# Chunk 0 of q and k is loaded tile by tile, each tile with its own semaphore

**Profiler page.** The page is one execution under the profiler, slowest core; times in us unless marked ns, Lnnn a source line. Parts: engine busy times, 40 slices in busy tenths (PEclk is TensorE's granted clock), DMA queues, the critical chain, the costliest instruction groups (busy, mean ns, idle before and its releaser), DMA issues.

```text
span 1019.7 us, 13197 instructions
## 1 busy us (share of the span) xinstructions
PE 1014.8 (100%) x4608; PEld 858.5 (84%) x4608; DVE 724.4 (71%) x1195; ACT 675.8 (66%) x1189; POOL 31.4 (3%) x38
## 2 busy tenths in 40 slices
PE   9999999999999999999999999999999999999998
PEld 8888888888888888888888888888888888888887
DVE  6999766667667666666558677867777777777665
ACT  7898877777777777777666556555555556555454
POOL 5700000000000000000000000000000000000000
PEclk9999999999999999999999999999999999999999
DMA  9800121140130131125361001002002002000001
GB/s 364 315 21 22 33 81 48 51 137 32 67 137 31 68 121 49 68 77 190 114 210 63 1 25 58 1 1 80 1 1 81 1 1 82 1 1 35 6 0 42
DMA packets 33874, 69.27 MB, mean 68 GB/s; under 512 B 2832, under 2 KB 18704, under 8 KB 33808
## 3 DMA queue, kind: packets, MB, share of 16 engines
q1 hardware_dynamic: 33232, 67.25, 18.9%
q10 hardware_dynamic: 576, 1.18, 0.3%
HBM read 44.56 MB, written 23.86 MB: 67 GB/s over the span
## 4 chain that ended last, share of the span: by engine, by line
PE 99%; DMA 0%; ACT 0%; ACTq 0%; issue 0%
PE psum L537 32%; PE psum L539 32%; PE psum L538 32%; PE psum L544 3%; DMA qk<-in_k 0%; PE psum L589 0%; ACT out_buf L1022 0%; PE psum L600 0%; ACTq L740 0%; PE psum L591 0%
## 5 line engine op out<-in xcount | busy, mean ns | idle before, releaser
L885 ACT ACTIVATE g_hi<-g 128x496 fp32r<-128x496 f32 (+1 forms) x384 | 237.7, 619 | 200.1 <-DVE g L1196 76.3
L1186 DVE TENSOR_TENSOR g_lo<-g,g_hi 128x496 fp32r<-128x496 f32 (+1 forms) x384 | 260.2, 678 | 137.7 <-ACT g_hi L885 135.4
L537 PE MATMUL psum<-g_hi,wout_hi 128*128 128x496 f32 (+1 forms) x768 | 295.4, 385 | 0.0
L539 PE MATMUL psum<-g_hi,wout_lo 128*128 128x496 f32 (+1 forms) x768 | 295.4, 385 | 0.0
L538 PE MATMUL psum<-g_lo,wout_hi 128*128 128x496 f32 (+1 forms) x768 | 295.4, 385 | 0.0
L539 PE MATMUL psum<-xop_hi,win_lo 128*128 128x496 f32 (+1 forms) x672 | 258.5, 385 | 0.0
L537 PE MATMUL psum<-xop_hi,win_hi 128*128 128x496 f32 (+1 forms) x672 | 258.4, 385 | 0.0
L538 PE MATMUL psum<-xop_lo,win_hi 128*128 128x496 f32 (+1 forms) x672 | 258.4, 385 | 0.0
L537 PEld LDWEIGHTS psum<-g_hi,wout_hi 128*128 128x128 f32 x768 | 144.2, 188 | 26.6
L538 PEld LDWEIGHTS psum<-g_lo,wout_hi 128*128 128x128 f32 x768 | 144.2, 188 | 26.5
L539 PEld LDWEIGHTS psum<-g_hi,wout_lo 128*128 128x128 f32 x768 | 144.2, 188 | 26.5
(11 more groups left out here) (105 smaller groups left out, 694.4 us busy)
## 6 DMA issues: line engine op xcount, KB each, us to landing
up_parts<-park_up SPq DMA_DIRECT2D x8, 896.0 KB, 4.3
qk<-in_q SPq DMA_DIRECT2D x15, 384.0 KB, 9.4
qk<-in_k SPq DMA_DIRECT2D x13, 384.0 KB, 10.8
stage_o<-in_w_out SPq DMA_DIRECT2D x16, 256.0 KB, 3.4
down_parts<-park_down SPq DMA_DIRECT2D x8, 512.0 KB, 2.9
raw<-in_vT SPq DMA_DIRECT2D x8, 496.0 KB, 4.8
x_tiles<-out_buf SPq DMA_DIRECT2D x8, 496.0 KB, 2.9
raw<-x_tiles SPq DMA_DIRECT2D x8, 496.0 KB, 4.2
```

The lines of the kernel that those rows point to most:

```text
L537: pe.matmul(out, a_hi, b_hi, start=start and i == 0, stop=False, **more)
L539: last = pe.matmul(out, a_lo, b_hi, start=False, stop=stop and i == len(operands) - 1, **more)
L885: act.activation(g_hi[:, tile, 0:W], g[:, tile, 0:W], ACT.Copy).then_inc(g_hi_made[tile], 1)
L1186: dve.tensor_tensor(g_lo[:, tile, 0:W], g[:, tile, 0:W], g_hi[:, tile, 0:W].bitcast(F32), ALU.subtract).then_inc(g_split[tile], 1)
```

**Old kernel.**

| what | value |
|---|---|
| time, median of 3 runs | 1021.45 us (1021.27 to 1021.47) |
| span of the profiled execution | 1019.7 us |
| TensorE busy | 1014.8 us (100%) |
| VectorE busy | 724.4 us (71%) |
| ScalarE busy | 675.8 us (66%) |
| GpSimd busy | 31.4 us (3%) |
| chain that ended last, PE's share | 99% |
| mean DMA rate over the span | 68 GB/s |

**Reference program.**

```python
def _attn_ref(q, k, v, tau):           # B, N, C = 1, 6016, 256; float32
    qn = q / (np.linalg.norm(q, axis=1, keepdims=True) + 1e-06)
    kn = k / (np.linalg.norm(k, axis=1, keepdims=True) + 1e-06)
    s = kn.transpose(0, 2, 1) @ qn / tau            # 256 x 256, sum over 6016 tokens
    s = s - s.max(-1, keepdims=True)
    a = np.exp(s)
    a /= a.sum(-1, keepdims=True) + 1e-09
    return (v @ a).astype(np.float32)

# then two MLPs over 6016 tokens, w_in 256 x 2048, w_out 2048 x 256
def _moe_ref(x, w_in, w_out):
    r = np.maximum(x @ w_in, 0.0)
    return (r * r) @ w_out

def _moe2_ref(x, w_in, w_out):
    h = x @ w_in
    return np.maximum(0.01 * h, h) @ w_out
```

**Change tried.** Chunk 0 is loaded as three tiles of q (by SyncE) and three of k (by ScalarE), 128 KB each. Each pair of tiles has a semaphore of its own. TensorE and ScalarE wait tile by tile in chunk 0; the waits for the other chunks are placed as before, and slot 0's count is one load lower, since chunk 0 no longer counts on it.

```diff
+        first_loaded = [sem(f"first_loaded{t}") for t in range(QK_TILES)]
...
+        def wait_loaded(engine, c, t):
+            slot, turn = c % QK_SLOTS, c // QK_SLOTS
+            if c == 0:
+                engine.wait_ge(first_loaded[t], 32)
+            elif t == 0:
+                engine.wait_ge(qk_loaded[slot], 32 * (turn if slot == 0 else turn + 1))
...
             sp.dma_start(edge[:, 0, 0, :], q_t[:, 0, :]).then_inc(edge_loaded[0], 16)
-            for c in range(EARLY_CHUNKS):
+            for t in range(QK_TILES):
+                sp.dma_start(qk[:, 0, 0, t, :], q_t[:, EDGES + t, :]).then_inc(first_loaded[t], 16)
+            for c in range(1, EARLY_CHUNKS):
                 sp.dma_start(qk[:, c, 0, :, :], q_t[:, chunk_tokens(c), :]).then_inc(qk_loaded[c], 16)
...
-            def wait_chunk(c):
+            def wait_tile(c, t):
                 if c not in SPLIT_CHUNKS:
-                    pe.wait_ge(qk_loaded[c % QK_SLOTS], 32 * (c // QK_SLOTS + 1))
+                    wait_loaded(pe, c, t)
...
             for c in MAIN_CHUNKS:
-                wait_chunk(c)
                 for t in range(QK_TILES):
+                    wait_tile(c, t)
                     for b in range(CB):
                         last = gram_chunk(b, c, t)
...
             act.dma_start(edge[:, 0, 1, :], k_t[:, 0, :]).then_inc(edge_loaded[0], 16)
-            for c in range(EARLY_CHUNKS):
+            for t in range(QK_TILES):
+                act.dma_start(qk[:, 0, 1, t, :], k_t[:, EDGES + t, :]).then_inc(first_loaded[t], 16)
+            for c in range(1, EARLY_CHUNKS):
                 act.dma_start(qk[:, c, 1, :, :], k_t[:, bass.ds(EDGES + c * QK_TILES, QK_TILES), :]
                               ).then_inc(qk_loaded[c], 16)
...
             for c in range(QK_CHUNKS):
                 slot = c % QK_SLOTS
-                act.wait_ge(qk_loaded[slot], 32 * (c // QK_SLOTS + 1))
+                wait_loaded(act, c, 0)
...
                 for t in range(QK_TILES):
+                    if t > 0:
+                        wait_loaded(act, c, t)
                     square_tile(square_of(c, t), qk[:, slot, :, t, :])
```

More of the change, by code:

```diff
@@ L509, in _ @@
                     wait_used(pool, SPLIT_CHUNKS[SPLIT_PLACES.index(SPLIT_PLACES[n])])
-                pool.wait_ge(qk_loaded[slot], 32 * (c // QK_SLOTS + 1))
+                wait_loaded(pool, c, 0)
                 for t in range(QK_TILES):
```

**After the run.** About level: a run takes 0.13% more time than it did.

| | before | after |
|---|---|---|
| median of 21 runs | 1021.7 us (1021.27 to 1022.42) | 1023.09 us (1022.32 to 1023.83) |
| ratio, 95% interval | | 1.0013 (1.0007 to 1.0019) |
| span of the profiled execution | 1019.7 us | 1020.9 us |
| last matmul starts | 1016.10 us | 1016.89 us |
| chunk 4's first matmul starts | 14.53 us | 15.51 us |

The change makes the kernel slower by 0.13%, about 1.4 us, where 1021.35 us was forecast; the time lies above the forecast's range (1020.4 to 1022.2 us). The profiled executions are 1.2 us apart.

What follows compares the result with a forecast made beforehand. PE, fed by DMA, was taken to bound the start, with the DMA rate setting chunk 4's arrival. PE's -0.94 us at tile 0 and +0.85 us at chunk 4 gave -0.1 us: 1021.35 us, range 1020.4 to 1022.2.

Steps and rivals of the forecast that it cites:

- The bound: At the kernel's start PE is the engine everything follows, fed by DMA, whose rate of 397 to 415 GB/s sets chunk 4's arrival.
- PE's start ahead of it: At chunk 0, tile 0 is there at about 4.4 us, so PE gains nearly the whole 0.94 us at the start.
- The way in which it would end on the other side: Smaller pieces move more slowly and queues lag: chunk 4 and all behind it 0.9 us later, 1022.3 us; no chance given.
- The 3 chances in 100: For the whole kernel, the chance 0.03 that the change makes it slower by over 0.2%.
- "within 0.2%": For the whole kernel, the chance 0.95 that its time stays within 0.2% of before.
- The step that failed: At chunk 4, same bytes in the same order at 397 to 415 GB/s, so PE waits about 0.9 us more there.
- the 9 us that loads wait in the queues: In the DMA queues, chunk loads wait some 9 us, which hides the two extra issues per queue of 0.45 us each.
- its sum: From the start to chunk 4: -0.94 us gained by PE, + 0.85 us waited again at chunk 4, = -0.1 us.
- The reason it gave for a slower DMA: At chunk 0, tile loads are pieces of a third of the size, moved more slowly; chunk 4 0.9 us later.

**Why the forecast was wrong.**

**The main cause.** Chunk 0 in six transfers instead of two makes the DMA slow at the start, where no backlog stands ahead: 303 instead of 407 GB/s between 3.5 and 5.6 us, and 0.25 MB less moved by 8 us, which is 0.6 us at 407 GB/s. The parts of the following loads also land further apart, and a user waits for the last of them. Chunk 1 is used from 9.37 us on, with PE 1.25 us idle before it, and chunk 4 has its last part at 15.45 instead of 14.49 us and its first matmul at 15.51 instead of 14.53 us. From there on PE has hardly a wait until the end, in both kernels, so most of those 0.98 us is carried through the kernel: the last matmul starts 0.79 us later (1016.89 against 1016.10 us). Another 0.4 us of the profiled execution stand behind it. The measured time is 1023.09 against 1021.7 us, 0.13% slower.

**What was right.** The bound was read rightly: the DMA sets when chunk 4 can begin, and PE's start ahead of it is worth nothing. PE did start on tile 0 0.9 us earlier (4.79 instead of 5.69 us), as forecast, and had lost it by chunk 1; in a second profile of the same kernel it was only 0.28 us earlier (5.41 us), because the edge's matmuls before it ran at the lower clock. The way in which it would end on the other side was named too: chunk 4 0.9 us late, 1022.3 us. Chunk 4 was 0.98 us late. That case had no chance of its own and lay just outside the range. The 3 chances in 100 were for more than 0.2% slower, which did not happen; "within 0.2%", given 95, held, but 0.2% of this kernel is 2 us, more than twice the delay that was at stake, so it says little for the reasoning.

**The step that failed: that chunk 4 still arrives at 14.53 us.** The forecast let the DMA keep its 397 to 415 GB/s, with the same bytes in the same order, and took the 9 us that loads wait in the queues as proof that the further transfers are hidden. So its sum had PE lose 0.85 us again at chunk 4; measured are 1.88 us (0.90 us early at tile 0, 0.98 us late at chunk 4). The 9 us is a median over loads of which most stand behind others; chunk 0's own loads, first in the queues, landed 4.2 to 4.5 us after their issue. Every kernel with transfers added at or ahead of chunk 0 showed a slow stretch before 8 us, and with chunk 2 cut in the same way, behind filled queues, chunk 4 was there at 14.48 us.

**The reason it gave for a slower DMA holds at most in part.** It spoke of pieces of a third of the size, which can mean rows of 1 instead of 3 KB, or transfers of 128 instead of 384 KB. It isn't the rows: with chunk 0 in rows of 1 KB but in one transfer each of q and k, chunk 0 arrived 0.33 us later (6.02 against 5.69 us) and chunk 4's matmuls started at 14.76 us, though that kernel's median of 1022.4 us leaves some cost open (0 to 0.17%); with three transfers each, waited for as a whole, chunk 0 arrived 2.00 us later in rows of 1 KB (7.69 us) and 2.05 us later in rows of 3 KB (7.74 us). Nor are small transfers slow in themselves: with all six tiles issued by SyncE the DMA moved them, beside a load of ScalarE, at 356 to 393 GB/s, and the whole transfers behind them at 170 to 197 GB/s. What goes with the loss is that there are more transfers at the start. The Trainium skill's page DMA: Bandwidth & Descriptors, section Why small descriptors are slow (HBM only), charges a packet about 3 cycles beside one for each 32 bytes, which is an estimated 6% for 1 KB against 3 KB rows; by that page, an estimated 0.1 us for chunk 0, a third of the 0.33 us measured and far from the 1 us of the change. The same page's section Rules for kernel authors advises to coalesce many small transfers into one large one; the traces agree for the start of this kernel; at chunk 2 the cut did not delay chunk 4.

**A term that wasn't in the sum: what the tile waits protect.** With chunk 0 in tiles but waited for as a whole the kernel took 1.0034 times the time of before (1.0021 to 1.0047), 3.4 us more and not 1.4. PE then stood for 2.33 us, its granted clock fell to a mean of 0.59 and 0.56 between 8 and 12 us (both levels, 1.2 and 2.4 GHz, occur there), and 36 matmuls took 9.70 instead of 8.04 us. With four matmuls on constants put into that gap they took 8.01 us, and the ratio was 1.0017. So the two halves of the change pull against each other: cutting the loads costs about 3.4 us by itself, using each tile as it comes gives back about 2 of them, by keeping PE at work in the gap.

**The rest, behind the last matmul.** 0.79 of the 1.2 us between the two spans stand before the last matmul; 0.4 us stand behind it (4.0 us from the last matmul to the end, against 3.6 us). The forecast had no term for it. The same 4.0 us are found in the second profile of the change and in the other kernels with two SyncE transfers added, 3.84 us with one added, and 4.2 to 4.3 us with four or five. These tenths count: the time of a run is its span and 1.6 to 1.8 us more in every kernel here, and with chunk 2 in six transfers the last matmul started only 0.07 us later, yet the kernel took 1022.84 us, 0.11% more than before (0.02 to 0.20%). Two more SyncE waits in the kernel before made 3.84 us of the stretch; the 0.24 us are too little to show in its time (1021.55 against 1021.56 us). What makes the stretch longer is not shown.

**What stays open** is what slows the early transfers and spreads the landing of their parts. It isn't the row size (above) and not the activation table's load, which was later in the change (3.11 instead of 2.15 us): with that load back at 2.15 us and the same six transfers the rate was 283 and 265 GB/s from 3.6 to 5.2 us. It isn't a fixed price of each transfer either. Two transfers more than before (tile 0, then the other two together) put chunk 4 at 16.59 us, in the slowest of 11 runs, and made the kernel 0.16% slower; four put it at 15.51 and 15.71 us in two profiles (0.13% and 0.10%), eight at 16.18 us (0.12%). Nor need both queues have small transfers: with only q cut, chunk 0 came at 8.37 us. Nor is it the two queues working at once: with all tiles from SyncE the slow stretch came too, from 6 us on. Four transfers of 8 KB each ahead of an uncut chunk 0 delayed it by 1.45 us, about 0.9 of which were its later issue. Chunk 1's k, too, was issued 0.96 us later in the change (2.62 instead of 1.66 us), and no run has a later issue without further transfers, so the two aren't told apart. Shown is that further transfers at the start do it, and that the same cut behind a backlog does not; why, and why the loss varies between about 1 and 2.3 us at chunk 4, is not.

**What to carry to other kernels.**

Before an early transfer is cut to let its user start sooner, look for the next wait for DMA down the line: if the bytes up to there fill the DMA's time, the early start is worth nothing, and every loss of rate is carried to the end. A DMA rate read from a kernel with few transfers at its start needn't hold once there are more; a backlog of several us protects only the transfers that stand in it. A mean rate doesn't tell when a load is complete either: look when its last part lands. And where PE must wait at the start, something has to keep it at work: waits by the tile, or matmuls on constants, were worth about 2 us here.

**What the runs showed that was not expected.**

- With further transfers at the start, stretches before 8 us ran at 154 to 303 GB/s; with chunk 2 cut the same way, at 359 to 374 GB/s between 7 and 10 us, and TensorE waited no longer for chunk 4.
- A gap of 1.96 to 2.70 us ahead of chunk 0 was followed, in four kernels, by stretches with a granted clock of 0.50 to 0.93, which made 36 matmuls take 9.70 or 9.72 instead of 8.04 us.
- In the change the counts of chunk 4's semaphore come in over 2.54 us instead of 1.70 us: the first 0.12 us later than before, the last 0.96 us.
- With both edges in the first transfer, PE stood for 1.02 us after its warm-up and then started its matmuls 0.43 us apart, at half speed, up to 9.94 us. The clock's column printed 1.00 there only because the record of the clock begins at 9.94 us; at the start of a kernel the distance of equal matmuls tells the clock, and the column doesn't. That record begins between 3.6 and 9.9 us in the kernels of this case.
- The stretch between the last matmul and the end of the span was 3.6 to 4.3 us long, by and large the longer the more transfers SyncE had been given; in the change it is 0.4 of the 1.2 us between the two profiled executions.
